# A linear-attention, expert-attention and channel-mix pipeline cut into half batches

### What does this kernel compute?

```python
# 1. linear attention with a decaying state, 8 heads of 48
for t in range(S):
    kt, vt, rt, wt = (k[:, :, t], v[:, :, t], r[:, :, t], w[:, :, t])
    cur = np.einsum('bhd,bhe->bhde', u[None] * kt, vt)
    y[:, :, t] = np.einsum('bhd,bhde->bhe', rt, state + cur)
    state = wt[:, :, :, None] * state + np.einsum('bhd,bhe->bhde', kt, vt)
# 2. four causal attention experts of head size 64, the best two of each token weighted and summed
logits = x @ w_gate
for e in range(4):
    q, k, v = x @ wq[e], x @ wk[e], x @ wv[e]
    scores = np.where(causal, -1e9, scale * (q @ k.transpose(0, 2, 1)))
    a = exp(scores - scores.max(-1)); a /= a.sum(-1) + 1e-9
    out += (weight of e for the token, 0 if not among its two) * (a @ v @ wo[e])
# 3. channel mix; x_prev is x shifted by one token within the batch
xk = mu_k * x + (1 - mu_k) * x_prev
xr = mu_r * x + (1 - mu_r) * x_prev
k = np.maximum(xk @ w_k, 0)            # 384 -> 1024
return sigmoid(xr @ w_r) * (k * k @ w_v)   # 1024 -> 384
```

### What was edited?

The whole pipeline now runs on eight half batches of three chunks (384 tokens). A half of the linear attention (four steps), the expert sum, the projections, the sigmoid branch and six attention steps make one round; the second half of a batch attends to the keys and values of both. All 24 first-layer matmuls of half h-1 are filler in the attention of half h, as whole groups of three; its 24 second-layer matmuls are filler in the linear steps of half h+1. Loads, decays and reloads go by chunk. The seven projection groups have seven PSUM banks of their own, the attention matrices of the linear part no longer share memory with the probabilities, and the last column of a half is kept (`edge`) for the shift of the next. The amount of arithmetic in the layers is the same; `keep_warm` is called for 100 matmuls in place of 148. The last block of the diff is TensorE's new main order; the one it replaces stands in the kernel before, from `for b in range(-1, NB)` of the tensor block on.

```diff
+HC = NC // 2
+TOK = HC * P
+NHF = 2 * NB
...
+STEPS = HC * QM
+TILES = 2 * STEPS
+A_STEPS = STEPS + 2
+L_STEPS = HC + 1
+SLOTS = 4
...
+SUM_BANK = (0, 1, 4)
+PROJ_BANK = (5, 2, 3, 7, 6, 0, 1)
...
 def mix_bank(hh, i):
-    if hh % 2 == 0 and hh != LAST - 1:
+    if i < FT and hh != LAST:
         return 7
-    return RING[(i + (GROUPS if hh == LAST else 0)) % 3]
...
 def fill_a(i):
-    if 1 <= i <= PAIR_STEPS:
-        q = PER_A * (i - 1)
-        return (q, q + 1), (q + 2, q + 3)
-    return (), ()
-def warm_a(i):
-    return 4 if i < 2 * QM else 2
-def warm_b(b, s, k):
-    return 1 if b == 0 else (2 if s < 2 else 1)
+    groups = {0: ((0,), (1,)), 1: ((), (2,)), 2: ((), (3,)), 3: ((), (4,)), 4: ((), (5,)), 5: ((), (6,)), 6: ((), (7,))}[i]
+    return tuple([q for g in place for q in range(KT * g, KT * (g + 1))] for place in groups)
...
 def fill_b(s, k):
-    lo, hi = MIX * s // B_STEPS, MIX * (s + 1) // B_STEPS
-    return range(lo + (hi - lo) * k // SLOTS_B, lo + (hi - lo) * (k + 1) // SLOTS_B)
+    n = s * SLOTS + k
+    lo, hi = MIX_OUT * n // (L_STEPS * SLOTS), MIX_OUT * (n + 1) // (L_STEPS * SLOTS)
+    return range(MIX_HID + lo, MIX_HID + hi)
...
+            def load_rkw(n):
+                b, c = divmod(n, NC)
+                tok = slice(c * P, (c + 1) * P)
+                if b > 0:
+                    sp.wait_ge(y_psum, n - NC + 1)
+                sp.dma_start(w_sb[:, c, :], wT[b, :, c, :]).then_inc(rkw_loaded[c], 16)
                 for t, src in ((r_sb, rT), (k_sb, kT)):
-                    sp.dma_start(t[:, :, tok], src[b, :, :, tok]).then_inc(rkw_loaded[i], 16)
...
+            for h in range(NHF - 1):
+                n0 = HC * (h + 1)
+                products(n0 + 2)
+                decayed(n0 + 2)
+                diagonal(n0)
+                diagonal(n0 + 1)
+                carried(n0)
+                if has(h + 2):
+                    products(n0 + 3)
+                    decayed(n0 + 3)
+                diagonal(n0 + 2)
+                carried(n0 + 1)
+                if has(h + 2):
+                    products(n0 + 4)
+                    decayed(n0 + 4)
+                carried(n0 + 2)
...
+            dve.wait_ge(const_ready, 1)
+            linear_step(0, 0)
+            for step in range(3):
+                decay(2, step)
+            linear_step(0, 1)
+            linear_step(0, 2)
+            decay(3, 0)
+            decay(3, 1)
+            decay(3, 2)
+            keys(0, 0)
+            decay(4, 0)
+            keys(0, 1)
+            decay(4, 1)
+            values(0, 0)
+            decay(4, 2)
+            values(0, 1)
+            values(0, 2)
+            gate_weights(0, 0)
+            for h in range(NHF):
+                n0 = HC * (h + 1)
+                for i in range(A_STEPS - 1):
+                    attention_step(h, i)
+                    if i == 0:
+                        gate_weights(h, 1)
+                    if has(h + 1) and 1 <= i < 4:
+                        decay(n0 + 2, i - 1)
+                if h == LAST:
+                    break
+                for s in range(L_STEPS):
+                    linear_step(h + 1, s)
+                    if s == 0:
+                        attention_step(h, A_STEPS - 1)
+                    if has(h + 2) and s < 2:
+                        for step in range(3):
+                            decay(n0 + 3 + s, step)
+                    for k in range(SLOTS):
+                        for q in fill_b(s, k) if has(h - 1) else ():
+                            mix(h - 1, q)
+                if h == 0:
                     dve.wait_ge(L_MU, 16)
                     d.tensor_scalar(omu_sb[:, :, :], mu_sb[:, :, :], -1.0, 1.0, ALU.mult, ALU.add).then_inc(omu_ready, 1)
...
+                first_column(h)
+                lerp(h, 1, 0)
+                lerp(h, 1, 1)
+                keys(h + 1, 0)
+                lerp(h, 1, 2)
+                keys(h + 1, 1)
+                for j in range(HC):
+                    values(h + 1, j)
+                    lerp(h, 0, j)
+                last_column(h)
+                gate_weights(h + 1, 0)
...
+            def projections(h):
+                pe.wait_ge(xT_ready, HC * (h + 1))
+                pe.wait_ge(state_sum, updates_until(HC * (h + 1)))
+                if h == 0:
+                    pe.wait_ge(L_QK, 16)
+                    pe.wait_ge(L_VG, 16)
+                for g in range(N_PROJ):
+                    if g in (1, 2) and h >= 2:
+                        pe.wait_ge(out_ready, (h - 2) * HC + g + 1)
+                    if g >= 5 and h > 0:
+                        pe.wait_ge(sum_ready, (h - 1) * KT + g - 4)
                     for t in range(KT):
-                        i = mm(bank[:, 4 + c % 3, 0:F], xr_sb[:, t, c * P:(c + 1) * P], wr_sb[:, t, :],
+                        if g < 2 * QM:
+                            i = mm(bank[:, PROJ_BANK[g], 0:TOK], wqk_sb[:, t, g * P:(g + 1) * P], xT_sb[:, t, :],
+                                   start=t == 0, stop=t == KT - 1)
+                        else:
+                            j = g - 2 * QM
+                            i = mm(bank[:, PROJ_BANK[g], 0:VW], xT_sb[:, t, j * P:(j + 1) * P], wvg_sb[:, t, :],
+                                   start=t == 0, stop=t == KT - 1)
+                    i.then_inc(proj_psum, 1)
+            def mix_gate(h):
...
+            for s in range(L_STEPS):
+                linear_step(0, s, -1)
+            projections(0)
+            for h in range(NHF):
+                pe.wait_ge(proj_act, (h + 1) * QM)
+                pe.wait_ge(proj_dve, (h + 1) * (QM + HC))
+                for i in range(A_STEPS - 1):
+                    attention_step(h, i, has(h - 1))
+                if h == LAST:
                     break
+                for s in range(L_STEPS):
+                    linear_step(h + 1, s, h - 1)
+                    if s == 0:
+                        attention_step(h, A_STEPS - 1, False)
+                experts_sum(h)
+                projections(h + 1)
+                pe.wait_ge(lerp_ready, (2 * h + 1) * KT)
+                if h == 0:
+                    pe.wait_ge(L_R, 16)
+                mix_gate(h)
+            for q in range(MIX_HID, MIX_HID + FT):
+                mix(LAST - 1, q)
+            attention_step(LAST, A_STEPS - 1, False)
+            for q in range(MIX_HID + FT, MIX_HID + 2 * FT):
+                mix(LAST - 1, q)
+            experts_sum(LAST)
+            for q in range(MIX_HID + 2 * FT, MIX):
+                mix(LAST - 1, q)
+            pe.wait_ge(lerp_ready, (2 * LAST + 1) * KT)
+            mix_gate(LAST)
+            for q in range(MIX):
+                mix(LAST, q)
```

More of the change, by code:

```diff
@@ L33 @@
 HV = 2 * DA
-NU = NC - 1
 RK_SLOTS = 4
@@ L249, in load_rk, with store @@
                 sp.dma_start(rk_sb[:, n % RK_SLOTS, :, :], rk[b, c]).then_inc(rk_loaded[n % RK_SLOTS], 16)
[L251 to L263, removed]
+            def store(h):
+                b, z = divmod(h, 2)
+                for t in range(HC):
+                    g = HC * h + t
+                    c = HC * z + t
+                    sp.wait_ge(out_ready, g + 1)
+                    sp.dma_start(out[b, c * P:(c + 1) * P, :], out_sb[:, g % 2, :]).then_inc(out_stored[g % 2], 16)
+            for n in range(HC):
+                load_rkw(n)
+                if n == 0:
                     sp.dma_start(u_sb[:, :], u).then_inc(L_U, 16)
[L265 to L268, removed]
+                load_rk(n)
+                load_v(n)
             sp.dma_start(wqk_sb[:, :, :], wqk).then_inc(L_QK, 16)
             sp.dma_start(wvg_sb[:, :, :], wvg).then_inc(L_VG, 16)
+            for n in range(HC, NC):
+                load_rkw(n)
+            load_rk(HC)
+            for n in range(HC, NC):
+                load_v(n)
             sp.dma_start(mu_sb[:, :, :], mu).then_inc(L_MU, 16)
-            for c in range(RK_SLOTS, NC):
-                load_rk(0, c)
-            load_batch(1)
             sp.dma_start(wo_sb[:, :, :], wo).then_inc(L_O, 16)
@@ L278, in _ @@
             sp.dma_start(wv_sb[:, :, :], w_v).then_inc(L_V, 16)
[L279 to L285, removed]
+            for n in range(RK_SLOTS, NC):
+                load_rk(n)
+            for h in range(NHF):
+                if has(h - 2):
+                    store(h - 2)
+                if has(h + 2):
+                    for j in range(HC):
+                        load_rkw(HC * (h + 2) + j)
+                    for j in range(HC):
+                        load_rk(HC * (h + 2) + j)
+                    for j in range(HC):
+                        load_v(HC * (h + 2) + j)
+            store(LAST - 1)
+            store(LAST)
             for o in out_stored:
-                sp.wait_ge(o, 16 * NB * NC // 2)
+                sp.wait_ge(o, 16 * NHF * HC // 2)
         @block.gpsimd
@@ L350, in carried @@
                 s = state[:, (c + 1) % 2, :, :, :]
```

(246 more changed lines are left out.)

594 lines of the change are left out of this document (208 added, 386 removed).

### Where does the old version spend its time?

One profiled execution on the slowest core, in us unless ns is written; L12 is line 12 of the kernel. 1 busy time (PEld: TensorE's weight loads), 2 busy tenths in 40 slices (PEclk: granted clock), 3 DMA queues, 4 the chain that ended last, 5 costly groups with the idle time before them and its releaser, 6 DMA issues.

```text
span 834.7 us, 12237 instructions
## 1 busy us (share of the span) xinstructions
PE 743.4 (89%) x5032; PEld 487.9 (58%) x5032; DVE 391.1 (47%) x719; ACT 249.2 (30%) x548; POOL 191.4 (23%) x203
## 2 busy tenths in 40 slices
PE   3557978778999789999999789999999899999998
PEld 3446655557867346566657345666665456655554
DVE  5963359763416877722127878522142445130000
ACT  0000103442123354333023454332143544252321
POOL 5774052213501531233102522313000000000000
PEclk9777979998999999999999999999999999999999
DMA  9600764000082300000091200000000000000000
GB/s 274 180 1 2 169 211 207 2 1 2 2 202 74 114 1 10 10 10 2 21 245 59 95 1 11 20 1 2 30 1 1 0 1 20 11 10 19 10 19 29
DMA packets 22520, 43.36 MB, mean 52 GB/s; under 512 B 1792, under 2 KB 15744, under 8 KB 22208
## 3 DMA queue, kind: packets, MB, share of 16 engines
q1 hardware_dynamic: 22464, 42.57, 17.3%
HBM read 37.84 MB, written 4.72 MB: 51 GB/s over the span
## 4 chain that ended last, share of the span: by engine, by line
PE 76%; DVE 12%; ACT 5%; DMA 3%; issue 2%; POOL 2%; SPq 1%; DVEq 0%; POOLq 0%
PE bank L728 66%; PE bank L732 5%; PE bank L883 3%; DVE nmax L557 3%; PE bank L879 3%; DVE dec L523 2%; DMA rk_sb<-in_rk 2%; ACT shared L405 2%; DVE shared L570 1%; ACT shared L416 1%; DVE idec L533 1%; DVE shared L587 1%; DVE idec L531 1%; DMA k_sb<-in_kT 1%; ACT act_sb L390 1%
## 5 line engine op out<-in xcount | busy, mean ns | idle before, releaser
L728 PE MATMUL bank<-xk_sb,wk_sb 128*128 128x384 f32 x384 | 145.6, 510 | 20.1 <-ACT act_sb L390 20.0
L728 PE MATMUL bank<-wv_sb,k_sb 128*128 128x384 f32 x384 | 137.2, 497 | 0.0
L728 PEld LDWEIGHTS bank<-xk_sb,wk_sb 128*128 128x128 f32 x384 | 68.4, 194 | 64.5 <-ACT act_sb L390 28.9
L728 PEld LDWEIGHTS bank<-wv_sb,k_sb 128*128 128x128 f32 x384 | 68.8, 190 | 42.2 <-issue 4.7
L557 DVE TENSOR_REDUCE nmax<-bank 128x1 f32<-128x128 f32 (+5 forms) x96 | 55.3, 617 | 73.7 <-PE bank L728 73.6
L405 ACT ACTIVATE shared<-bank,nmax 128x128 f32<-128x128 f32 (+5 forms) x96 | 60.0, 629 | 72.3 <-DVE nmax L557 72.3
L416 ACT COPY shared<-bank 128x512 f32<-128x512 f32 (+1 forms) x96 | 48.1, 534 | 77.9 <-PE bank L732 77.6
L732 PE MATMUL bank<-ident,shared 128*128 128x128 f32 x336 | 50.9, 287 | 17.9 <-DVE shared L570 14.5
L728 PE MATMUL bank<-ident 128*128 128x128 f32 x296 | 53.3, 311 | 14.8 <-DVE idec L533 14.1
L342 POOL TENSOR_TENSOR shared<-ident,bonus 128x1024 f32<-128x1024 f32 x24 | 45.3, 1897 | 86.8 <-PE bank L883 76.4
L549 DVE TENSOR_TENSOR out_sb<-bank,sg_sb 128x384 f32<-128x384 f32 x24 | 13.4, 557 | 109.3 <-PE bank L728 109.1
(11 more groups left out here) (85 smaller groups left out, 1038.2 us busy)
## 6 DMA issues: line engine op xcount, KB each, us to landing
rk_sb<-in_rk SPq DMA_DIRECT2D x24, 384.0 KB, 12.3
v_sb<-in_v SPq DMA_DIRECT2D x12, 512.0 KB, 6.4
w_sb<-in_wT SPq DMA_DIRECT2D x12, 455.0 KB, 8.3
r_sb<-in_rT SPq DMA_DIRECT2D x12, 448.0 KB, 9.5
k_sb<-in_kT SPq DMA_DIRECT2D x12, 448.0 KB, 10.8
out<-out_sb SPq DMA_DIRECT2D x24, 192.0 KB, 1.9
wk_sb<-in_w_k SPq DMA_DIRECT2D x1, 1536.0 KB, 12.1
wv_sb<-in_w_v SPq DMA_DIRECT2D x1, 1536.0 KB, 15.3
```

Source lines behind the costliest of these rows:

```text
L728: return nc.tensor.matmul(out, lhsT, rhs, start=start, stop=stop)
```

### How fast was the old version?

| | |
|---|---|
| time, median of 3 | 835.87 us (834.24 to 836.14) |
| time of the profiled execution | 836.43 us |
| its span | 834.7 us |
| PE (matmul) busy | 743.4 us, 89%, 5032 instructions |
| DVE busy | 391.1 us, 47% |
| ACT busy | 249.2 us, 30% |
| POOL busy | 191.4 us, 23% |
| mean granted TensorE clock | 0.961 |
| chain of work that ended last | PE 76%, DVE 12%, ACT 5%, DMA 3% |

### Faster or slower?

The kernel now needs 2.6% less time.

| | before | after |
|---|---|---|
| time, median | 835.06 us (833.24 to 836.14, 4 runs) | 812.33 us (811.41 to 813.17, 4 runs) |
| span of the profiled execution | 834.7 us | 809.7 us |
| PE busy | 743.4 us, 5032 records | 727.8 us, 4936 records |
| DVE busy | 391.1 us | 413.4 us |
| mean granted TensorE clock | 0.961 | 0.970 |

The kernel became faster by 22.7 us: the ratio is 0.974, with a 95% interval of 0.970 to 0.978. The forecast was 798 us with a range of 779 to 820, so the direction held and the size was 60% of the 38 us expected.

A forecast was written before the change was run, and what follows sets the result against it. TensorE was taken to bound the kernel (busy 169.2 of 180 us). The start gives about 35 us and a little more, Relu waits 12 against joints 12: 836 minus about 38, near 798 us, range 779 to 820.

The forecast's parts named there:

- the shorter unfilled start: First 265 us, where nothing fills: after the change 143 us stand unfilled, losing 72 instead of 107 us; about 35 us won.
- a little more: In the start: an unsized gain on top of the 35 us, as smaller first loads and shorter steps come in.
- The mask waits: Steady part: two decays now stand between linear steps, where waits on the masks already cost 25.3 us.
- the loss before the change: First 265 us of the kernel before: real work priced at about 158 us by columns, so 107 us lost.
- whole groups of filler save Relu waits: Steady part: Relu waits of 20.0 us in 17 places should mostly go, a whole group following an earlier Relu; 12 us won.
- splitting their work should not bind: Steady part: VectorE is busy only 97 of 180 us and GpSimd less, so splitting their work should not bind.
- the steady part: Rounds after the start: 12 us won on Relu waits against 12 us lost at joints.
- four more joints: Steady part: four more filled joints (drain, projection evacuation, gates, table loads, refill) at an estimated 3 us each, 12 us lost.
- The strongest way to the other side: Seven joints and thinly filled small-tile attention steps cost 7 us more each, clock falling: 49 against 38, 847 us; slower 0.07.

### Why the forecast had the right sign, and why it promised too much

**The main cause of the gain is the shorter unfilled start, and that part was right.** The forecast gave 35 us and "a little more" for it: three chunks, half a projection, six attention steps and half a linear round without filler, in place of twice that. The trace shows it directly. Up to the first sigmoid branch (about 265 us before, 135.3 us after) TensorE idled 60.2 us before and 32.8 after, and spent 53.3 and 33.7 us on identity matmuls: 47.0 us less of both. With both kernels cut to two batches, the time outside the steady batches came out as 109.1 us before and 59.4 us after, 49.7 us less; the end has little part in it, for from 764 us on TensorE idled 3.0 us in each kernel.

The term was mis-sized by some 12 to 15 us. The forecast put that unfilled stretch at 143 us, and it took 135.3. The whole difference lies in the three first chunks, 26.5 us where 35 had been put down; the other pieces came out as priced (setup 20.0 for 20, projections 11.5 for 11, attention 39.0 for 40, the rest up to the sigmoid branch 38.3 for 37). The mask waits are the piece it had in the wrong place: it counted the 25.3 us as a danger for the steady rounds, while 24.4 of them lay in the start, where 8.8 were left. Of the other few us the loss before the change was priced too low: 107 us, where idle time and identity matmuls alone make 113.5.

**That whole groups of filler save Relu waits was right.** The forecast gave 12 us, because with groups of three kept together a matmul group follows a Relu that lies a step back. The waits of TensorE on the Relu fell from 20.0 to 4.1 us, and with the filler split across the places again the kernel took 826.3 instead of 812.3 us: 14 us, measured with the collision told below still there.

**The step that failed is "splitting their work should not bind".** The forecast read VectorE's load as 97 of 180 us and GpSimd's as less, concluded that neither could bind, and set the steady part at nought: 12 us won on the Relu against 12 us for four more joints. In fact a steady batch went from 181.5 to 188.2 us (the two lengths of each kernel, subtracted and halved). Shares of busy time said nothing of when the two engines run together. The cause is a wait that disappeared with the change. In the kernel before, the attention matrices of the linear part (`att`) shared memory with the probabilities, and so GpSimd had to hold back the next diagonals until the last transposes of the running attention:

```diff
-                if c >= 2:
+                if n >= 2:
                     pool.wait_ge(y_psum, n - 1)
-                elif b > 0:
-                    pool.wait_ge(pt_psum, b * len(PARTS))
```

With memory of their own, the diagonals start as soon as they can, which is right behind the decayed factors in the middle of the attention steps: 6.3 us of GpSimd work without a gap (257.98 to 264.29 us in the trace). VectorE's scalar operations on the probabilities stood still for it (3.05 us instead of 0.16, and 2.06 instead of 0.73 for the pair behind), TensorE ran out of filler and waited 3.56 us, and right after it the granted clock of a 10 us window was 0.66 (a mixture of the two levels, 1.2 and 2.4 GHz), so that scores that had taken 0.92 us took 1.65. With nothing but such a wait put back, before the first two diagonals of each half, the kernel took 782.97 us instead of 812.33: the lost wait cost 29.4 us, more than the whole gain of 22.7 us. There are seven such bursts, one in each attention but the last, so 4.2 us each on average. They don't weigh alike: in the later first halves TensorE waited 3.56 us, in the second halves 2.04. Since the last attention has none, the split by two lengths books one burst too many on the batches and about 4.2 us too much on the start (an estimate); that brings its 49.7 us near the 47.0 us read from the trace.

The Trainium skill, "SBUF — State Buffer", section "Who interferes with whom", says that VectorE and GpSimd share one pair of SBUF ports under an exclusive lock and that the second to issue blocks fully; of VectorE's operations it names `copy` and `tensor_scalar` among those that can take the pair, in their two-port modes, and `tensor_reduce` and operations with at most one SBUF input outside those modes among those that don't. The trace agrees: the two-element `TENSOR_SCALAR` took 3.05 us inside the burst, the `RECIPROCAL` next to it, also inside the burst, its usual 0.17, and a pair of `TENSOR_REDUCE` 1.02 us inside it (258.47) and outside (267.77). That it is this lock is read from the coincidence in time and from what moving GpSimd's work did; no run here isolated the port itself.

**The strongest way to the other side was half right.** It named small attention steps, latency bound and thinly filled, and a clock that falls in the gaps, at 7 us for each of seven joints between rounds, 49 us in all. Waits and a lower clock did come in the attention steps, but for another reason and not because of the joints. With the diagonals out of the way the small steps were no trouble: with all of GpSimd's burst at the end of the attention (779.85 us for the kernel) the distance of two rounds was 178.8 us, under the 181.5 us of the kernel before. The joints together with the other changed waits therefore cost less than the Relu waits had.

Together: 49.7 us outside the steady batches, less 4 x 6.7 = 27 us on them, is the 22.7 us measured. This regroups the same four times and is no check of its own; that the parts are real rests on the trace of the start (47.0 us) and on the wait put back (29.4 us). The forecast of 38 us landed in its range (779 to 820 us) partly by luck, for two misses of opposite sign took each other away: the start was taken too small by 12 to 15 us, and the steady part, set at nought, too well by 27. With the wait put back the kernel gains 51 to 52 us over the kernel before, more than the 38 us of the forecast. What stays open is how the steady batch would divide between joints, copies of transposed probabilities (waits of 16.0 us in all after, 6.6 before) and drains; no run took these apart. The forecast's 3 us for a joint came from no row, and no run measured it.

### What carries over to other kernels?

When buffers are given memory of their own, look for the waits that the sharing had forced: one of them may have kept two engines from running at the same time. Before an engine counts as harmless because its busy share is low, ask when its longest unbroken burst now starts and which short operations of another engine run then. For a pipeline with an unfilled first round, halve the round first: its gain is once the length saved, while every cost of the new joints is paid in each round, so the two must be measured apart, for instance by running both kernels at two lengths.

### What did the runs show of the hardware that was not expected?

In this trace a VectorE operation held back by GpSimd was not let in at the first end of a GpSimd instruction when these followed each other without a gap. The one of 3.05 us began during the third decayed factor (259.26 to 259.94), and sat through the fourth and the first diagonal until 262.46; the same happened at 446.51 us (3.04 us). Where it began inside the first diagonal, in the attention of a second half, it was held for 0.94 us, to that diagonal's end. The lengths of the two-element operation (ns: least, median, most; 48 of them) show it by kernel; the kernel before had only shorter holds of the kind, the longest 0.99 us. Before the change:

```profile
L565 DVE TENSOR_SCALAR rinv<-rsum x48: 156/158/990, 127.1 to 709.5; 128x2 f32<-128x2 f32 x48
```

After the change:

```profile
L569 DVE TENSOR_SCALAR rinv<-rsum x48: 155/158/3047, 65.1 to 740.1; 128x2 f32<-128x2 f32 x48
```

With GpSimd's burst at the end of the attention:

```profile
L570 DVE TENSOR_SCALAR rinv<-rsum x48: 154/157/160, 65.2 to 707.3; 128x2 f32<-128x2 f32 x48
```

A wait of TensorE of 3.56 us, with matmuls at full clock before it, was followed by a 10 us window with a mean clock of 0.66, while waits of up to 1.5 us in the run without the collision left the clock at 1.00 in the windows shown. Waits of 2.04 us went either way: with one that ended at 171.62 us the window from 171 to 175 us had a clock of 0.59, with another that ended at 359.94 us the window from 359 to 363 us had 1.00. So here a stall could cost more than its length: in the kernel with the collision PE's busy time, for the same 4936 records, was 13.9 us longer than without it, beside 18.9 us more of idle time.
